# Six rounds of 31 levels in place of five of 63 in the search that routes tokens to experts

**Profile.** How to read it: one execution, slowest core, us unless ns; L and a number is a source line. 1 busy time by engine, 2 the same in 40 slices (tenths; PEclk the granted TensorE clock), 3 DMA queues, 4 the chain that set the end, 5 groups by cost and what they waited for, 6 DMA issues and landing times.

```text
span 1022.6 us, 22803 instructions
## 1 busy us (share of the span) xinstructions
PE 977.8 (96%) x9293; PEld 592.3 (58%) x9293; DVE 517.3 (51%) x1210; ACT 456.8 (45%) x1078; POOL 289.6 (28%) x282
## 2 busy tenths in 40 slices
PE   5879999999999999999999999997999999999996
PEld 4746655565565566556556655454555665655553
DVE  5665454554455455445544521366666667565200
ACT  4566566657656566666656545500111110211220
POOL 1055223433343243334324400002022222131311
PEclk9789999999999999999999999997999999999999
DMA  6661211211211211111120000004224134043400
GB/s 201 205 195 36 55 32 44 67 31 38 75 31 30 66 47 31 60 53 30 30 73 23 30 11 26 1 16 155 79 93 147 58 136 147 24 170 140 178 23 24
DMA packets 51336, 74.44 MB, mean 73 GB/s; under 512 B 27040, under 2 KB 45600, under 8 KB 48800
## 3 DMA queue, kind: packets, MB, share of 16 engines
q1 hardware_dynamic: 43504, 31.98, 10.9%
q0 software_dynamic: 5376, 34.61, 9.1%
q10 hardware_dynamic: 2352, 6.40, 2.0%
HBM read 58.80 MB, written 9.44 MB: 67 GB/s over the span
## 4 chain that ended last, share of the span: by engine, by line
PE 84%; DVE 6%; DMA 3%; POOL 2%; issue 2%; ACT 1%; SPq 1%; POOLq 0%; ACTq 0%; DVEq 0%
PE banks L1500 24%; PE banks L1515 23%; PE banks L1648 10%; PE banks L1658 5%; PE banks L1427 3%; PE banks L1547 3%; PE banks L1602 2%; DMA work<-x_rows,idx 2%; PE banks L1447 2%; DVE work L1181 2%; PE banks L1464 2%; POOL work L791 2%; PE banks L1422 2%; PE banks L1405 2%; PE banks L1671 2%
## 5 line engine op out<-in xcount | busy, mean ns | idle before, releaser
L1500 PE MATMUL banks<-xT,wi 128*128 128x384 f32 x768 | 274.1, 495 | 2.5 <-DVE g L1036 1.4
L1515 PE MATMUL banks<-wo,g 128*128 128x392 f32 x672 | 245.4, 501 | 0.0
L728 POOL TENSOR_TENSOR work<-work 128x384 f32<-128x384 f32 x112 | 130.6, 1185 | 244.1 <-ACT work L644 233.2
L1500 PEld LDWEIGHTS banks<-xT,wi 128*128 128x128 f32 x768 | 140.4, 190 | 96.2 <-DVE work L1036 5.9
L1515 PEld LDWEIGHTS banks<-wo,g 128*128 128x128 f32 x672 | 121.2, 190 | 74.0
L841 ACT ACTIVATE sp<-banks 128x384 f32<-128x384 f32 x128 | 62.8, 491 | 201.9 <-PE banks L1500 201.9
L1648 PE MATMUL banks<-work 128*128 128x384 f32 x384 | 142.7, 503 | 0.4 <-ACT work L943 0.2
L1036 DVE SCALAR_TENSOR_TENSOR g<-banks,sp 128x384 f32<-128x384 f32 x112 | 62.1, 555 | 144.8 <-ACT sp L845 144.8
L734 POOL TENSOR_TENSOR work<-work 128x384 f32<-128x384 f32 x84 | 85.6, 1033 | 127.6 <-ACT work L651 127.5
L1658 PE MATMUL banks<-work 128*128 128x384 f32 x336 | 119.4, 495 | 0.0
L950 ACT ACTIVATE work<-banks 128x384 f32<-128x384 f32 x64 | 31.4, 491 | 185.4 <-PE banks L1648 185.4
(11 more groups left out here) (178 smaller groups left out, 993.5 us busy)
## 6 DMA issues: line engine op xcount, KB each, us to landing
work<-in_f SPq DMA_DIRECT2D x64, 72.0 KB, 2.1
work<-in_k SPq DMA_DIRECT2D x64, 72.0 KB, 2.0
work<-in_q SPq DMA_DIRECT2D x64, 72.0 KB, 2.0
work<-in_v SPq DMA_DIRECT2D x32, 144.0 KB, 2.2
x_rows<-x2s SPq DMA_DIRECT2D x7, 576.0 KB, 3.3
xT<-work SPq DMA_DIRECT2D x94, 36.0 KB, 1.9
work<-in_w_outT ACTq DMA_DIRECT2D x3, 1024.0 KB, 6.6
wi<-in_w_in ACTq DMA_DIRECT2D x1, 1536.0 KB, 10.0
```

The lines of the kernel that those rows point to most:

```text
L728: ops.tensor_tensor(dst[rows, z, :], src[rows, s, :], expo[rows, (7 * u + e) % EXPO, :], ALU.mult).then_inc(done, 1)
L1500: last = nc.tensor.matmul(h_ps[:, n % 2, 0:TOK], wi[:, kk, ft * P:(ft + 1) * P], xT[:, t % 2, kk, :], start=(kk == 0), stop=(kk == KT - 1))
L1515: last = nc.tensor.matmul(x2_ps[:, m, 0:OW], g[:, n % 4, m * P:(m + 1) * P], wo[:, ft, :], start=(ft == 0), stop=(ft == FT - 1))
```

**Old kernel.**

| | us |
|---|---|
| median of three runs | 1026.24 |
| lowest, highest | 1022.81, 1027.55 |
| the profiled execution's own time | 1024.45 |
| its span in the trace | 1022.6 |
| TensorE busy over the span | 977.8 (96%) |
| VectorE busy over the span | 517.3 (51%) |
| one pass beside a search, 751.50 to 791.14 us: length | 39.64 |
| TensorE busy in it | 38.91 |
| VectorE busy in it | 25.96 |
| ScalarE and GpSimd busy in it | 6.37 and 9.03 |

**Task.**

```python
def _moe2_ref(x, w_gate, w1, w2):          # x 3072 x 384, w1 8 x 384 x 1024, w2 8 x 1024 x 384
    logits = x @ w_gate
    order = np.argsort(-logits.flatten())
    assigned = -np.ones(N); counts = np.zeros(E); cap = N // E
    for idx in order:                      # largest logit first, over all tokens and experts
        tok, e = idx // E, idx % E
        if assigned[tok] >= 0 or counts[e] >= cap:
            continue
        assigned[tok] = e
        counts[e] += 1
    for e in range(E):
        mask = assigned == e
        out[mask] = np.maximum(x[mask] @ w1[e], 0.0) @ w2[e]
```

**Modification.** The search has six rounds of 31 levels instead of five of 63; both divide the range by 2 to the power of 30. The two points of a round stay one product apart, and from one round to the next there are four products instead of five or six. The points of the list's part move with them: the sums go from step 34 to 33, the ties from 38 to 36, the own tokens from 41 to 39, the list from 48 to 47. Beside the first search there is one row product, then three, instead of one and four; the number of row products in all is the same.

```diff
-ROUNDS = 5
-TMAX = 63
+ROUNDS = 6
+TMAX = 31
 KEY_SPAN = 4.0
 LAST_STEP = KEY_SPAN / (TMAX + 1) ** ROUNDS
...
-POINT_AT = (53, 54, 11, 12, 17, 18, 23, 24, 28, 29, 34, 38, 41, 48)
+POINT_AT = (53, 54, 11, 12, 15, 16, 19, 20, 23, 24, 27, 28, 33, 36, 39, 47)
 
 LAST_POINT_AT = {OWN: 16, LIST: 30}
...
 ROWS_FIRST = (3, 2, 7)
-ROWS_BESIDE = [1, 4] * (ROUNDS - 1) + [1, 5, 3, 3]
+ROWS_BESIDE = [1, 3] * (ROUNDS - 1) + [1, 5, 3, 3]
 ROWS_BESIDE += [FT * TT - sum(ROWS_FIRST) - sum(ROWS_BESIDE), 0]
```

**After the run.** The kernel now needs 0.87% less time.

| | before | after |
|---|---|---|
| median | 1025.8 us (4 runs) | 1017.64 us (4 runs) |
| lowest, highest | 1022.81, 1027.55 | 1015.83, 1018.07 |
| span of the profiled execution | 1022.6 us | 1014.0 us |

The ratio is 0.9913, with a 95% interval of 0.9892 to 0.9934: the median is 8.2 us lower, where 1025 us and at least 1020.5 us had been forecast.

A forecast was written before the change was run, and what follows sets the result against it. The prediction took TensorE, working through 48 products per expert, to bound the kernel. Six passes at -0.2 us (-1.2 us) and the first search (-0.1 us) took 1026.2 - 1.3 to about 1025 us, range 1020.5 to 1030.

The forecast's parts named there:

- a pass lost only some 0.1 us of waiting, net: Rest of the pass: loses the last round's 0.25 us wait, gains five of 0.05, list loses perhaps 0.1 of waiting.
- each round cost TensorE 0.86 us: TensorE's cost of a 31-level round beside its products: 0.94 us less about 0.08 us for narrower counting matmuls.
- TensorE bounds the passes, and the search runs between its products: Where the change acts: TensorE works through one expert's 48 products, about 0.65 us each, the next expert's search threaded between.
- A round of 63 levels costs TensorE 0.94 us beside its products: TensorE in a round without waits: 4.82 us with six products, written as 4.82 - 6 x 0.65 = 0.94 us.
- VectorE's comparison falls from 1.79 to about 1.0 us: VectorE's comparison in each round: 1.79 us on 1512 elements, about 1.0 us on 744.
- Counting matmuls on 31 columns save 0.08 us a round against 63: A round's 24 counting matmuls: 0.92 us with 63 columns, 0.76 with 3, so 31 should save about 0.08 us.
- Each new round waits 0.05 us for VectorE, 0.25 us a pass: New four-product round: TensorE's 3.45 us against a VectorE loop of about 3.5 us, so about 0.05 us wait each.
- From the list to the next transposes it stays 8.22 us, since the gather's DMA ends it: List's matmuls to next transposes: stays 8.22 us, ended by the gather's DMA, now holding one product more and the first round.
- The list, with a product more ahead of it, loses perhaps 0.1 us of waiting for VectorE: At the list in each pass: one product more ahead of it, so perhaps 0.1 us less waiting.
- The sum of -0.2 us a pass: Net change of a pass, from product, rounds and waits: -0.2 us, giving -1.2 us in six passes.
- The first search, -0.1 us: First search, beside the previous layer's rows: four intervals of 4.4 us become five of 3.5, -0.1 us.

**Why the prediction was wrong.**

What failed is the account of what TensorE spends beside its products. By the prediction a pass lost only some 0.1 us of waiting, net, and each round cost TensorE 0.86 us; in the traces a pass lost about 1.2 us of waiting and a round cost 0.80 us.

The main cause of the gain is this: with 31 levels the 24 counting matmuls of a round take 0.61 us in place of 0.755 up to the next product's start, so that six rounds cost TensorE 6 x 0.80 = 4.80 us a pass where five cost 5 x 0.95 = 4.75. The sixth round is nearly free, and what the shorter comparison and the earlier list take away in TensorE's waits, for VectorE and for the gathered rows, some 1.2 us a pass, is gained in full. With 63 columns put back in those matmuls alone, and six rounds kept, a pass rose from 38.34 to 39.21 us and the kernel took 1024.38 us, against 1025.21 us before. With the list's points alone put back it took 1020.18 us.

Point by point:

- *TensorE bounds the passes, and the search runs between its products.* Right. After the change it is busy 38.31 us of a pass of 38.38.
- *A round of 63 levels costs TensorE 0.94 us beside its products.* Right. The prediction writes it as 4.82 - 6 x 0.65, which is 0.92; with the 0.645 us that a product takes it is 0.95.
- *VectorE's comparison falls from 1.79 to about 1.0 us.* Right: 0.99 us.
- *Counting matmuls on 31 columns save 0.08 us a round against 63.* This term was mis-sized. It was taken half way between the rows with 63 and with 3 columns. In fact 31 columns cost what 3 cost, and the saving is 0.145 us a round; over the five rounds that lie between transposes and list, the 0.065 us that were missing are 0.3 us a pass. The Trainium skill, "TensorE: Matmul & The Clock Gate", section "Back-to-back issue gap", gives one floor of about 60 cycles for 1 to 64 columns. By the traces 31 columns sit on such a floor (0.61 us / 24 = 25 ns), but 63 do not (0.755 us / 24 = 31 ns). Here the measurement decides.
- *Each new round waits 0.05 us for VectorE, 0.25 us a pass.* Wrong. The loop that runs through VectorE and the counting matmuls is shortened by these matmuls too, and rounds of 3.38 to 3.40 us hold no such wait.
- *From the list to the next transposes it stays 8.22 us, since the gather's DMA ends it.* Wrong by 0.27 us in that pass and by 0.14 to 0.32 us in the five in which a search starts: 7.95 us with a product more. The gather had been late by a wait of its own: VectorE's first comparison, 1.73 us long, stretched GpSimd's issue of the gather's second part to 1.83 us, and with a comparison of 0.93 us, over before that part begins, it is 0.95. With that comparison alone made 2.48 us long, the issue took 2.17 us and the transposes waited 0.58 us. The wait was also larger than the 0.36 us in its row: with 31 levels and the list at its old place the stretch took 7.3 to 7.4 us where the rows were there in time, which with 63 columns makes 7.5 to 7.6 us, an estimate, against 8.22. The Trainium skill, "SBUF — State Buffer", section "Who interferes with whom", says that a VectorE instruction with two SBUF inputs contends with a GpSimd instruction that reads SBUF. The traces agree for the part that began well after the comparison had, if issuing the gather reads its token numbers (`idx`) from SBUF, which no run here tests; the part that had begun 0.53 us before the comparison kept its 0.95 us.
- *The list, with a product more ahead of it, loses perhaps 0.1 us of waiting for VectorE.* It lost about 0.2: from the own tokens' matmuls to the list, 4.87 us held seven products before (776.83 to 781.70) and 5.30 us hold eight after (772.47 to 777.77), 0.43 us more for 0.65 us of product. Waits of under 0.1 us before the sums and at the start of the pass had not been counted at all.
- *The sum of -0.2 us a pass.* Measured -1.14 on average over five. Between transposes and list it was -1.0 (31.42 to 30.44 us) in place of -0.2: 0.3 from the columns, 0.25 from the waits that did not come, the rest from waits that had been taken too small. From the list to the transposes it was -0.16 on average in place of 0: four passes gained 0.14 to 0.32 us, and the last, in which no search starts, lost 0.16.
- *The first search, -0.1 us.* It gained 0.7: four intervals of 4.41 us became five of 3.38.

What failed as a whole is that TensorE's waits were counted one by one, from those that caught the eye. A check by the pass would have shown more: 48 products of 0.645 us, the transposes' 1.2, five rounds of 0.95 and the list's 0.61 come to 37.5 us, while the pass from 789.92 to 829.61 us took 39.7. The same sum for the pass after, with six rounds of 0.80, is 37.6 us against a pass of 38.4 that is free of waits, so some 0.8 us are small search matmuls and gaps. That leaves about 1.4 us of waits before, where the prediction had counted 0.35 and the gather's. The outcome owes something to chance as well: of the 8.6 us between the two traces, about 1.3 lie ahead of everything that the change touches (668.15 against 666.84 us to the first counting matmuls) and are spread between executions. The passes alone, 5.7 us for five of them, would still have been far from the -0.2 us a pass of the forecast.

What stays open is how the gain divides between the shorter comparison and the earlier list. Alone, the list gave 0.59 us a pass to the kernel before, and taking it back cost 0.48 us after. Five rounds of 31 levels with the list at its old place gave 1.39 us, but do without the sixth round's 0.80 us of TensorE. The two overlap: with the list alone moved, the gather's second part was still issued in 1.83 us, and the transposes waited 0.20 us at most. From the list to the transposes, the passes of one execution differed by 0.9 us at the same work (7.44 and 8.32 us, with the list's points put back), and the shares move with that.

**What to carry to other kernels.**

Where one engine works in order and waits here and there for short chains of others, add up its own work over a whole period and subtract it from the period before costing a change: the rest is what a change can win. More rounds of a narrower search can cost TensorE hardly more than fewer wide ones (here 4.80 against 4.75 us a pass), when its small matmuls get cheaper with fewer columns. And a long VectorE operation beside a gather issued by GpSimd can delay the gather, here by 0.9 us beside 1.73 us and 1.2 us beside 2.48 us, so the place of such an operation is worth a look.

**What the runs showed of the hardware.**

- 24 matmuls with 128-column weights took 0.61 us to the next product's start with 3 columns (f16) or 31 (bf16) and 0.755 us with 63 (bf16), at a granted clock of 1.00; the price does not rise in a straight line between 3 and 63 columns.
- An issue of an indirect DMA by GpSimd that began 0.15 us or more after the start of a VectorE comparison on two SBUF inputs, and before its end, ended 0.81 to 0.87 us after that comparison, in each of the six traces that hold such a case, for comparisons of 0.93 to 2.48 us; undisturbed it took 0.95 us. One that began within 0.06 us of the comparison's start, or before it, took 0.94 to 0.99 us, with two exceptions, both the first part of a first gather: 1.04 and 1.11 us.
